# Rows of y stored two tiles behind, and expert 1's weights split ahead of the loop, in a fused attention + MoE + MoE kernel

**Profiler page.** The page is one execution under the profiler, slowest core; times in us unless marked ns, Lnnn a source line. Parts: engine busy times, 40 slices in busy tenths (PEclk is TensorE's granted clock), DMA queues, the critical chain, the costliest instruction groups (busy, mean ns, idle before and its releaser), DMA issues.

```text
span 945.7 us, 15967 instructions
## 1 busy us (share of the span) xinstructions
PE 871.7 (92%) x4849; PEld 706.3 (75%) x4850; DVE 576.8 (61%) x1695; ACT 408.2 (43%) x706; POOL 289.5 (31%) x455
## 2 busy tenths in 40 slices
PE   6999999999998599999999999798889999899996
PEld 5787777777677478887877888677677777777774
DVE  6777888888866474856766857453462345234634
ACT  2555546555553252443543634143342335133542
POOL 7444445444435113223231332221211211221121
PEclk7999999999999699999999999799999999999998
DMA  4344445457623461624354615144461253315110
GB/s 132 105 119 115 123 122 147 130 142 217 184 84 95 168 200 35 205 91 160 105 186 160 219 45 195 35 131 152 166 211 44 66 185 116 129 48 192 44 36 23
DMA packets 59419, 119.61 MB, mean 126 GB/s; under 512 B 12142, under 2 KB 20846, under 8 KB 59380
## 3 DMA queue, kind: packets, MB, share of 16 engines
q1 hardware_dynamic: 50052, 97.01, 33.1%
q0 software_dynamic: 9184, 22.10, 7.3%
q10 hardware_dynamic: 144, 0.04, 0.0%
HBM read 104.40 MB, written 17.20 MB: 129 GB/s over the span
## 4 chain that ended last, share of the span: by engine, by line
PE 61%; DVE 13%; DMA 10%; issue 8%; ACT 2%; SPq 2%; POOL 1%; POOLq 1%; DVEq 0%; ACTq 0%
PE ps L710 19%; PE ps L684 19%; PE ps L470 6%; PE ps L457 5%; DMA xg<-y,ent_next 4%; DMA xg<-x,ent_next 4%; PE ps L465 4%; DVE ps L968 3%; DVE wlo L1197 2%; DMA k_raw<-in_k 2%; PE ps L428 1%; PE ps L440 1%; PE ps L429 1%; PE ps L441 1%; ACT h_s L871 1%
## 5 line engine op out<-in xcount | busy, mean ns | idle before, releaser
L1197 DVE TENSOR_TENSOR wlo<-stage,whi 128x1024 fp32r<-128x1024 f32 x136 | 160.8, 1221 | 41.0 <-ACT whi L780 39.4
L780 ACT CAST whi<-stage 128x1024 fp32r<-128x1024 f32 x136 | 135.2, 1048 | 0.0
L457 PE MATMUL ps<-probT,v_s 128*65 128x448 f32 (+4 forms) x384 | 103.3, 392 | 4.4 <-POOL probT L1434 4.3
L710 PE MATMUL ps<-whi,hT_hi 128*128 128x512 f32 x344 | 106.8, 434 | 0.0
L684 PE MATMUL ps<-whi,xT_hi 128*128 128x512 f32 x344 | 94.1, 396 | 11.3 <-issue 7.6
L866 ACT ACTIVATE h_s<-ps 128x512 f32<-128x512 f32 x43 | 25.7, 599 | 171.9 <-PE ps L684 171.9
L1541 POOL DMA_INDIRECT out<-y_s,y_idx x24 | 27.5, 1147 | 232.6 <-DVE y_s L1379 201.8
L710 PE MATMUL ps<-wlo,hT_hi 128*128 128x512 f32 x344 | 97.7, 408 | 0.0
L710 PE MATMUL ps<-whi,hT_lo 128*128 128x512 f32 x344 | 97.6, 406 | 0.0
L684 PE MATMUL ps<-wlo,xT_hi 128*128 128x512 f32 x344 | 93.5, 395 | 0.0
L684 PE MATMUL ps<-whi,xT_lo 128*128 128x512 f32 x344 | 93.0, 393 | 0.0
(11 more groups left out here) (257 smaller groups left out, 1656.8 us busy)
## 6 DMA issues: line engine op xcount, KB each, us to landing
stage<-in_moe_w SPq DMA_DIRECT2D x128, 512.0 KB, 4.4
q_raw<-in_q SPq DMA_DIRECT2D x64, 144.0 KB, 3.2
k_raw<-in_k SPq DMA_DIRECT2D x64, 144.0 KB, 3.3
v_s<-in_v SPq DMA_DIRECT2D x32, 162.5 KB, 2.3
x<-o_rows SPq DMA_DIRECT2D x8, 512.0 KB, 4.7
kB<-cum_hl SPq DMA_DIRECT2D x64, 2.2 KB, 1.7
table<-entry POOLq DMA_INDIRECT x43, 2.7
table<-tinit SPq DMA_DIRECT2D x2, 288.0 KB
```

Source lines behind the costliest of these rows:

```text
L457: mm = pe.matmul(ps[0:D + 1, OT_AT + lo:OT_AT + hi], v_s[h % 3][:, t, :], probT[:, col:col + hi - lo], start=(t == 0), stop=(t == QT - 1 o ...
L710: mm = pe.matmul(y_ps, h[:, kk * P:(kk + 1) * P], w2_sl(w[b], kk), start=(hf == 0 and wi == 0 and kk == 0), stop=(hf == 1 and wi == 2 and ...
L780: act.copy(whi[b][:, c, :], stage[:, c, :]).then_inc(w_hi[c], 1)
L1197: dve.tensor_tensor(wlo[b][:, c, :], stage[:, c, :], whi[b][:, c, :].bitcast(F32), ALU.subtract).then_inc(w_lo[c], 1)
```

**Starting point.**

| | before |
|---|---|
| median of 3 runs | 950.83 us (948.22 to 951.77) |
| the profiled execution's own time | 947.22 us |
| its span | 945.7 us |
| mean granted TensorE clock | 0.964 |
| PE busy | 871.7 us (92%) |
| DVE busy | 576.8 us (61%) |
| ACT busy | 408.2 us (43%) |
| POOL busy | 289.5 us (31%) |
| chain that ended last: PE, DVE, DMA, issue | 61%, 13%, 10%, 8% |
| in the chain: the gathers xg<-y and xg<-x | 4% and 4% |

**Reference program.**

```python
x = attn_out.transpose(0, 2, 1, 3).reshape(2304, 512)
# layer 1 routes on cosine similarity, layer 2 on a plain product
xn = x / (np.linalg.norm(x, axis=-1, keepdims=True) + 1e-06)
logits = xn @ en.T / tau             # layer 2: logits = x @ w_gate
expert_idx = np.argmax(logits, axis=1)
probs = softmax(logits)
gate_w = probs[np.arange(N), expert_idx]
for e in range(8):
    mask = expert_idx == e
    h = np.maximum(x[mask] @ w1[e], 0.0)        # 512 -> 1024
    out[mask] = gate_w[mask, None] * (h @ w2[e])  # 1024 -> 512
```

**Modification.**

- y is stored two tiles behind: in each turn GpSimd issues the gather of a tile, and stores the y of the tile two before it; a store with rows out of range is added ahead of each layer's stream to keep the counts. Waits on `y_ready` and `y_out` move by one. In layer 0 the store of y stands before that of the entries.
- Expert 1's chunks are loaded one per second head from head 19 on, and 5 of the 8 are split by ScalarE and VectorE between the heads and the loop; the first tile in the loop splits the other 3.
- TensorE waits for w1's and w2's chunks apart, and for `x_lo` only before the products that read it.
- 36 small matmuls (`FILL`) stand ahead of the loop.
- The last head's squares are summed by ScalarE and added on GpSimd, not on VectorE; `reserve` is moved to the last head.

```diff
-    WARM_UP = 56
+    WARM_UP, FILL = 56, 36
+    AHEAD = 5
-        NEXT_AT = {HEADS - 7: (0, 1), HEADS - 6: (2,), HEADS - 5: (3,), HEADS - 4: (4,), HEADS - 3: (5,), HEADS - 1: (6,)}
+        NEXT_AT = {HEADS - 2 * CH + 3 + 2 * c: c for c in range(CH - 1)}
...
             first_slots(B - 1, range(1, 2), 3, 6)
+            warm_up(FILL)
...
-                        for c in range(CH):
-                            pe.wait_ge(w_lo[c], ne)
...
+                            pe.wait_ge(w_lo[DC - 1], ne)
                             pe.wait_ge(x_hi, nx)
-                            pe.wait_ge(x_lo, nx)
                             for hf in range(NHALF):
                                 for wi, (x, w) in enumerate(((xT_hi, whi), (xT_hi, wlo), (xT_lo, whi))):
+                                    if hf == 0 and wi == 2:
+                                        pe.wait_ge(x_lo, nx)
...
-                            pe.wait_ge(y_ready, tile.get(1, m))
+                            pe.wait_ge(y_ready, tile.get(1, 1 + 2 * m))
...
+                            pe.wait_ge(w_lo[CH - 1], ne)
...
@@ ScalarE, between the heads and the loop
-            act.activation(sq_j[:], o_rows[(B - 1) % 2][:, :, DM - D:DM], ACT.Square).then_inc(sq_last, 1)
+            for t in range(QT):
+                sq = act.activation(sq_j[:, t, :], o_rows[(B - 1) % 2][:, t, DM - D:DM], ACT.Square,
+                                    accum_out=ssq_b[:, t:t + 1])
+            sq.then_inc(sq_last, 1)
             relu(1)
             turned_hi(0)
             turned_hi(1)
+            split_hi(1, 0, 2)
             route_exp(B, B - 1)
+            split_hi(1, 1, 2)
+            split_hi(1, 2, 2)
             act.wait_ge(x_turned, 3)
             act.copy(xT_hi[:], x_ps).then_inc(x_hi, 1)
+            for c in range(3, AHEAD):
+                split_hi(1, c, 2)
...
@@ VectorE, between the heads and the loop
-            dve.wait_ge(ssq_done, B)
-            dve.wait_ge(sq_last, 1)
-            link(dve.tensor_reduce(ssq_b[:], sq_j[:], AX.X, ALU.add))
-            link(dve.tensor_tensor(ssq[:, LATE:GT], ssq[:, LATE:GT], ssq_b[:], ALU.add))
-            dve.sem_inc(ssq_done, 1)
...
+            for c in range(AHEAD):
+                split_lo(1, c, 2)
+            dve.wait_ge(y_out, 16)
+            dve.memset(y_idx[:], OOB).then_inc(y_ready, 1)
...
@@ VectorE, tile body
-                            dve.wait_ge(y_out, tile.get(16, 16 * m - 16))
+                        dve.wait_ge(y_out, tile.get(16, 32 * m))
                         dve.tensor_copy(y_idx[:], ent_cur[:, 1:2])
...
+                if m == 0:
+                    expert(0, 2, 0, m, range(AHEAD, CH))
+                    expert(1, 3, 1, m, range(CH))
+                with dve.Fori(1 - m, E // 2) as ep:
...
@@ GpSimd, tile body
                     rows_of(m, entries, j, tile.get(1, m) if m else n)
+                    store_y(m, tile.get(1, 2 * m) if m else n)
                     if m == 0:
                         store_entries(n)
-                    store_y(m, tile.get(1, m) if m else n)
                     tile.add()
...
@@ GpSimd, after the last tile of a layer
+                for late in range(2):
+                    store_y(m, tile.get(1, 2 * m + late))
+                    if m == 0:
+                        store_entries(tile.get(1, late))
```

More of the change, by code:

```diff
@@ L372, in _ @@
                 if h in NEXT_AT:
-                    load_weights(0, 1, 1, chunks=NEXT_AT[h])
+                    load_weights(0, 1, 1, chunks=(NEXT_AT[h],))
                 if h % HALF == 2 and h > HALF:
@@ L672, in _, with tile_body @@
                         ne = pe.snap(2 * ep + b + 1 + E * m)
-                        for c in range(CH):
-                            pe.wait_ge(w_lo[c], ne)
-                        def tile_body(j, split, b=b, m=m):
+                        def tile_body(j, split, b=b, m=m, ne=ne):
                             n = tile.get()
                             nx = n if m == 0 else tile.get(1, 1)
+                            pe.wait_ge(w_lo[DC - 1], ne)
                             pe.wait_ge(x_hi, nx)
-                            pe.wait_ge(x_lo, nx)
                             for hf in range(NHALF):
                                 for wi, (x, w) in enumerate(((xT_hi, whi), (xT_hi, wlo), (xT_lo, whi))):
+                                    if hf == 0 and wi == 2:
+                                        pe.wait_ge(x_lo, nx)
                                     for c in range(DC):
@@ L720, in _ @@
                 if m == 0:
-                    pe.wait_ge(y_ready, tile.get())
+                    pe.wait_ge(y_ready, tile.get(1, 1))
                     turn_rows(y_s, yT_ps).then_inc(r_turned, 1)
@@ L857, in _ @@
                     act.copy(xT_hi[:], x_ps).then_inc(x_hi, 1)
-                with act.Fori(0, E // 2) as ep:
-                    for b in range(2):
[L860 to L892, removed]
@@ new lines, in expert, with tile_body @@
+                def expert(e, nw, b, m, chunks):
+                    def tile_body(j, split):
+                        n = tile.get()
+                        act.wait_ge(h_done[0], n)
+                        act.activation(h_s[:, 0:512], h_ps[0], ACT.Relu).then_inc(h_relu[0], 1)
+                        if split:
+                            for c in chunks[0:2]:
+                                split_hi(1 - b, c, nw)
+                        act.wait_ge(h_done[1], n)
+                        act.activation(h_s[:, 512:1024], h_ps[1], ACT.Relu).then_inc(h_relu[1], 1)
+                        act.wait_ge(h_turned[0], n)
+                        act.copy(hT_hi[:, 0:512], hT_ps[0]).then_inc(h_hi[0], 1)
+                        act.wait_ge(h_turned[1], n)
+                        act.copy(hT_hi[:, 512:1024], hT_ps[1]).then_inc(h_hi[1], 1)
+                        if m == 0:
+                            route_turned(tile.get(1, 1), yT_ps)
+                        if split:
+                            for c in chunks[2:4]:
+                                split_hi(1 - b, c, nw)
+                        act.wait_ge(x_turned, tile.get(1, 2 + m))
+                        act.copy(xT_hi[:], x_ps).then_inc(x_hi, 1)
+                        if split:
+                            for c in chunks[4:5]:
+                                split_hi(1 - b, c, nw)
+                        if m == 0:
+                            route_exp(tile.get(1, B))
+                        if split:
+                            for c in chunks[5:]:
+                                split_hi(1 - b, c, nw)
+                        tile.add()
+                    tile_loop(act, m, e, tile_body, True)
@@ L893, in _ @@
+                if m == 0:
+                    expert(0, 2, 0, m, range(AHEAD, CH))
+                    expert(1, 3, 1, m, range(CH))
+                with act.Fori(1 - m, E // 2) as ep:
+                    for b in range(2):
+                        expert(act.snap(2 * ep + b), act.snap(2 * ep + b + 2 + E * m), b, m, range(CH))
                 if m == 0:
@@ L1155, in add_tokens @@
                 dve.wait_ge(cnt_done, 1)
-                link(dve.tensor_tensor(firsts[:, :, 0:3], firsts[:, :, 0:3], first_ps[:, :, 0:3], ALU.add))
+                link(dve.tensor_tensor(firsts[:, :, 0:3], firsts[:, :, 0:3], first_ps[:, :, 0:3], ALU.add),
+                     dve.tensor_scalar(short[:], rk_ps[0:1, 0:EARLY], -1.0, float(P), ALU.mult, ALU.add))
+                dve.sem_inc(first_read, 1)
             def reserve():
-                link(dve.tensor_scalar(short[:], rk_ps[0:1, 0:EARLY], -1.0, float(P), ALU.mult, ALU.add))
                 link(dve.scalar_tensor_tensor(out=scum[0][0:1, 0:EARLY], in0=short[:], scalar=0.0,
                                               in1=scum[0][0:1, 0:EARLY], op0=ALU.max, op1=ALU.add))
-                dve.sem_inc(first_read, 1)
             def first_tokens(f, ent, rows):
@@ L1217, in routing_step @@
                     add_tokens()
-                    reserve()
                     first_tokens(firsts[:, 0, :], ent_first[:, 0:4], ent_first[:, 0:1])
@@ L1251, in _ @@
                 else:
+                    reserve()
                     dve.wait_ge(x_hi, 1)
@@ L1341, in _ @@
                 if m == 1:
-                    dve.wait_ge(y_out, tile.get(16, -16))
+                    dve.wait_ge(y_out, tile.get(16))
                     dve.memset(y_s[:], 0.0)
-                    dve.memset(y_idx[:], OOB).then_inc(y_ready, 1)
+                    dve.memset(y_idx[:], OOB).then_inc(y_ready, 2)
                     dve.wait_ge(x_hi, tile.get(1, 1))
                     x_low()
-                with dve.Fori(0, E // 2) as ep:
-                    for b in range(2):
[L1349 to L1376, removed]
-                            dve.wait_ge(y_out, tile.get(16, 16 * m - 16))
[L1378 to L1387, removed]
-                        tile_loop(dve, m, e, tile_body, True)
@@ new lines, in expert, with tile_body @@
```

(62 more changed lines are left out.)

**Forecast.** TensorE was taken to bound both layers, its waits being what could be won. Gains of 19.7 + 10 + 10.2 = 40 us, less 1 to 2 us, gave 912 us, range 904 to 926.

**Effect.** New time over old: 0.9585, so faster.

| | before | after |
|---|---|---|
| median | 950.67 us (948.22 to 951.77, 4 runs) | 911.16 us (908.26 to 913.17, 4 runs) |
| ratio | | 0.9585, 95% interval 0.9553 to 0.9618 |
| the profiled execution | 947.22 us, span 945.7 us | 911.04 us, span 909.5 us |
| mean granted TensorE clock | 0.964 | 0.98 |
| PE / DVE / ACT / POOL busy, us | 871.7 / 576.8 / 408.2 / 289.5 | 862.7 / 576.8 / 408.9 / 294.7 |

What follows compares the result with a forecast made beforehand.

Steps and rivals of the forecast that it cites:

- The sum: Whole kernel: 19.7 us of gather waits, 10 us of lower clock and 10.2 us at expert 1's start, 40 us gained.
- 19.7 us of waits for a gather: Tiles after one that splits weights: of eleven TensorE waits, 22.7 us, all but expert 1's first go.
- about 10 us of lower clock: After most gather waits: twelve matmuls took 4.35 us, not 2.75; this 1.6 us loss, counted six times, goes.
- The start of expert 1: TensorE's 7.6 us wait for three chunks and 24 slow products (8.10 us, not 5.46) go with five chunks ahead: 10.2 us.
- The late y: Tile after a split: VectorE writes y behind two chunks, so GpSimd's store and next gather come late; gather takes 6.26 us.
- One wait of about 3.0 us: Expert 1's first gather, its issue held by the last batch's scatters, still waits; most of the second tile's y_ready delay hides behind it.
- One to two us: Taken off the gain for VectorE some 6 us behind, the second tile's y_ready, and gathers still late under weight loads.
- The fill and the moved squares: The fill and the moved squares: worth under 1 us either way.
- The way to a slower kernel: Store queues behind a 6 us gather, VectorE waits for landing; 14 splitting tiles lose 64 us, about 975 us; slower 0.03.

**Why the prediction was right.**

The main cause of the measured outcome is the order of GpSimd's work. Before, the gather for the next tile stood behind the store of the y just computed. At a tile behind one that splits weights the gather was issued 3.6 us before TensorE was ready for it and took 6.3 us. TensorE waited for gathers eleven times, 22.7 us in all, and with seven of these waits its granted clock fell to the lower of its two levels for a while. Storing y two tiles behind lets the gather go first, 8.8 us before it is needed. With the old order alone put back into the changed kernel the time was 936.8 us, against 911.2 us: 26 us of the 39.5 us gained. With the new order, and neither the chunks split ahead nor the separate waits of TensorE, the kernel took 915.3 us, 34 us less than the kernel before beside it.

Point by point:

- The sum had 19.7 us of waits for a gather go, and about 10 us of lower clock behind them. Right in the main: the stretches with these waits became 25.8 us shorter (10.1 in layer 0, 15.6 in layer 1). Two costs that the sum lacked are inside that number: tiles that are longer by 0.05 us in layer 0 and 0.08 us in layer 1, some 2.7 us in all, and 24 products at the lower clock at the start of layer 1 (8.49 us; 5.73 before), 2.8 us. Without them it is 31 us against the 29.7 forecast; and 31 us is what the same stretches gained in the kernel with the new order and neither of the other two parts, which has neither cost.
- The start of expert 1 was to give 10.2 us. It gave 10.0 us (7.6 in the second tile, where TensorE had waited for weights, and 2.4 in the third). But the reason was only half of the truth: I gave it to the five chunks split ahead. Without them, and all else changed, the kernel took 907.6 us, no longer than with them. TensorE's separate waits for w1's and w2's chunks hide the late chunks just as well, because w2's are needed 7 us after w1's. Only with both parts undone did the wait come back (9.1 us, 915.3 us in all). I had read those waits in the diff and given them no term.
- The prediction said that GpSimd may not issue the next gather until it has stored a y that VectorE writes late, behind two chunks. The late y is the step that failed. In the kernel before, y was written about 0.7 us later than its products allowed, and with the two chunks moved behind it the kernel took 950.7 us, as before. The gather comes late by the order itself: y, store, table load, copy of the entries and issue take 5.0 us from the writing of y, and at nine of the eleven waits the gather took 5.7 to 7.0 us beside weight loads (at the other two it was issued later still, 7.2 and 8.3 us into the tile). The change was the right one for either reason, so the number didn't suffer.
- One wait of about 3.0 us was to stay, for the first gather of expert 1, with the wait for y hidden behind it. It came out the other way round. TensorE waited 5.1 us in the same tile for its turn of y, which awaits an empty store's `y_idx`, which awaits the landing of the first store; the gather landed at 309.4 us, behind that wait. Without it TensorE would have come to the gather's turn at about 306.4 us (311.55 less 5.1), an estimate that leaves the forecast 3.0 us; with the old order put back, the wait for this gather was 5.9 us. The second tile lasted 21.2 us, as long as it took before until its last product, so the sum was not hurt. I had put the delay down to VectorE's five chunks; the trace shows that VectorE was done at 299.9 us and waited until 304.9 us for the store, which landed beside the weight loads that the early chunks had let loose (DMA share 0.88 from 300 to 315 us; 0.50 without chunks ahead, where the store took 3.0 us and TensorE waited 1.7 us). The Trainium skill has a reason of this kind in "DMA: Bandwidth & Descriptors", section "Issuing engines are not separate DMA queues": transfers started from SyncE and GpSimd run on the same 16 DMA engines and interleave. The traces agree in that the same store took 5.9 us with the loads and 3.0 us without; no run separates the engines from other shared parts.
- One to two us were to be lost on these waits and on late gathers. 5.5 us were, by the two costs in the first point.
- The fill and the moved squares were to be worth under 1 us. No run takes either out alone, so that stays open.
- The way to a slower kernel was a y_s held until its store had landed, in each tile that splits. It did not come: in the loop VectorE waited for the landing of a store of y once, the 4.9 us before the added empty store.

So the sum of 40 us was close for the medians (39.5 us) and high for the profiled pair (36.2 us). It held because its two large terms were read from losses that the trace shows outright, and not because each reason was right. That the medians meet it within a microsecond is in part luck: the executions of one kernel spread over 4 to 5 us in this comparison, and 5.5 us of cost had been put at 1 to 2.

**What to carry to other kernels.**

When an engine that works in order has both a latency-bound fetch and a store to issue, put the fetch first and let the store lag by one more turn; compare the time at which the fetch may be issued, plus its length under load, with the time at which it is needed. Two remedies for one wait don't add: before giving a term to the visible one, ask what another hunk of the same diff does to the same wait. An earlier load has a bill elsewhere, here on the landing of a small store that another engine awaited.

**What the runs showed of the hardware that was not expected.**

- Semaphore waits that are long satisfied were not free in TensorE's stream here: with two more of them in each tile, and one moved in between the products, a tile took 12.91 us, and 12.83 us without in layer 1 (13.96 and 13.91 in layer 0). The 12.83 us came back in both kernels that had the old waits with the new order. Over the 41 tiles of the loop that is some 2.7 us. No run separates the two added waits from the moved one.
- The same kernel had two levels at the start of layer 1: 24 products in 8.49 us (granted clock 0.50 from 600 to 606 us) in a run where TensorE had waited 2.1 us for the gather before them, though 112 small matmuls stood ahead of that wait, and 5.76 us (clock 1.00) in a run where it had waited 0.5 us. The two profiled executions took 911.04 and 908.00 us. In the other kernels with the new order it was low after a wait of 1.9 us, and full after 1.3 and 0.3 us. The Trainium skill, "TensorE: Matmul & The Clock Gate", Part 1, gives 1.2 GHz for the idle and 2.4 GHz for the busy state of the array, and says of the slow matmuls at a kernel's start that their number varies from run to run; these runs agree with the two levels, and show such a difference in mid-kernel. No length of wait decided it alone: in the kernel before, one wait of 1.95 us was followed by twelve products in 4.35 us, and one of 1.94 us by twelve in 2.75 us.
- An indirect store of 128 rows of 2 KB landed in 3.0 us without weight loads beside it and in 5.9 us with them.
- Slow gathers of 128 rows go with the weight loads, and not with VectorE's splits: in the changed kernel the gather at 849.4 us ran beside 3.4 us of splits and no load, and took 3.8 us; that at 642.8 us ran beside both and took 6.6 us; most with neither took 3.3 to 3.8 us.
